# Regrouping side work of the second MLP, and a changed start of the attention

### What does this kernel compute?

```python
# attention: q, k, v are (2, 8, 768, 64), n_sink = 4, window = 128
keep = (pos[None, :] < n_sink) | ((rel >= 0) & (rel < window))
scores = np.where(keep, q @ k.T / sqrt(64), -1e9)
a = np.exp(scores - scores.max(-1)); a = a / (a.sum(-1) + 1e-9)
x = (a @ v)                          # regrouped to 1536 x 512
# first MLP: w_in 512 x 2048, w_out 2048 x 512
h = x @ w_in
g = (a0 + a1*h + a2*h*h + a3*h**3) / (1 + |b0|*|h| + |b1|*h*h + 1e-6)
x = g @ w_out
# second MLP, same shapes
h = x @ w_in2
out = (h / (1 + np.exp(-1.702 * h))) @ w_out2
```

### Which lines change?

In the second MLP, the low part of the weight sums of pair q + 1 is made in pair q's turn instead of two pairs ahead, on GpSimd and, for the high part, on ScalarE. VectorE's token sums and low parts are cut into smaller pieces in other places, and the products wait for the pieces that they read. One of the eight parts of `down_pair` goes between p_3 and p_4. At the start, q and k of the first unit are loaded over the queues of SyncE and ScalarE, the sinks are loaded by 4 loads that spread a row over 32 partitions each instead of 24 loads after a zero fill, `v_ex` is filled later, and TensorE transposes the identity 10 times before and 6 times after the first transposes.

```diff
             for c in range(3):
-                load_qk(0, c)
+                for h in range(2):
+                    sp.dma_start(q_nat[:, 2 * c:2 * c + 2, h, :], q_h[h, :, 2 * c:2 * c + 2, :]).then_inc(qk_loaded[c], 16)
             load_v(0)
+            for i in range(SINK):
+                sp.dma_start(v_snk[i:P:SINK, :, :, :].rearrange("p u h d -> p (u h) d"),
+                             v_sinks[i].to_broadcast([P // SINK, 2 * UNITS, D])).then_inc(v_snk_loaded, 16)
...
-            sp.wait_ge(snk_zeros, 1)
-            for j in range(2):
-                load_sinks(sp, j)
...
             for q in range(ALL_PAIRS):
                 if q == 0:
-                    wi_low(1)
+                    wi_low(1, 0)
+                    wi_low(1, 1)
                     wo_low(FT - 3)
-                if q == 1:
-                    wo_low(FT - 2)
-                    wo_low(FT - 1)
+                elif q + 1 < ALL_PAIRS:
+                    wi_low(q + 1, 1)
                 if q + 2 < ALL_PAIRS:
                     wi_sums(q + 2)
-                    wi_low(q + 2)
+                    wi_low(q + 2, 0)
+                if q in (1, 2):
+                    wo_low(FT - 3 + q)
...
+            def keep_busy(times):
+
+                for _ in range(times):
+                    pe.transpose(PT_bank[1][:, 0:P], ident[:, :], ident[:, :])
+
             pe.wait_ge(ident_ready, 1)
+            keep_busy(10)
             transpose_qk(0, 0)
+            keep_busy(6)
...
             def p_1(q):
...
-                        pe.wait_ge(xs_lo, 4 * (q // PAIR))
+                        pe.wait_ge(xs_lo, 7 * (q // PAIR) - 2)
...
             def p_7(q):
                 pe.wait_ge(m16_ready, q + 1)
+                if q and q % PAIR == 0:
+                    pe.wait_ge(xs_lo, 7 * (q // PAIR) - 1)
...
             def p_4(q):
                 pe.wait_ge(c22_ready, q + 1)
+                if q and q % PAIR == 0:
+                    pe.wait_ge(xs_lo, 7 * (q // PAIR))
...
                 p_3(q)
+                if q:
+                    down_pair(q - 1, DOWN[0:1])
                 p_4(q)
                 if q == 0:
                     down(FT - 1, LAST + FT - 1, TB - 1)
                 else:
-                    down_pair(q - 1)
+                    down_pair(q - 1, DOWN[1:])
...
+            load_first_k(0)
             sc.preload_act_table_set("natural_log_exp_and_others")
-            act.wait_ge(snk_zeros, 1)
-            for j in range(2, NQ - 2):
-                load_sinks(act, j)
+            load_first_k(1)
+            load_first_k(2)
             qk_high(0, 0)
...
                 if q == 1:
                     take_x2(TB - 1)
-                    wo_high(FT - 2)
-                    wo_high(FT - 1)
+                if q in (1, 2):
+                    wo_high(FT - 3 + q)
...
                 sc.activation(sg[:, 0, 0:HALF], a_bank[:, 0:HALF], ACT.Sigmoid, scale=GATE_SLOPE).then_inc(sg11_ready, 1)
+                if q and q + 1 < ALL_PAIRS:
+                    wi_high(q + 1, 1)
...
-                if q + 2 < ALL_PAIRS:
-                    wi_high(q + 2, 1)
-                if t + 1 < TB and p in (2, 3, 4, 5):
-                    xs_high(t + 1, p - 2)
+                if t + 1 < TB and p in (3, 4, 5, 6):
+                    xs_high(t + 1, p - 3)
...
-            ve.memset(v_snk[:, :, :, :], 0.0).then_inc(snk_zeros, 1)
             ve.memset(v_ex[:, :, :, :].bitcast(F32), 0.0).then_inc(vx_zeros, 1)
...
                 ve.tensor_tensor(m16[:, :], c_bank[:, 0:HALF], p1[:, :], ALU.add).then_inc(m16_ready, 1)
+                if t and p == 0:
+                    xs_low(t, T4)
...
+                if t + 1 < TB:
+                    if p == 3:
+                        x_sum(t + 1, T1)
+                    if p == 4:
+                        x_sum(t + 1, T2)
+                    if p in (5, 6, 7):
+                        xs_low(t + 1, (B11, B22, T2)[p - 5])
                 dve.wait_ge(g2_hi, q + 1)
                 dve.wait_ge(gate_ready, q + 1)
                 ve.tensor_tensor(G2[q % 2][:, LO, :, :], sg[:, :, :], G2[q % 2][:, HI, :, :].bitcast(F32), ALU.subtract).then_inc(g2_lo, 1)
-                if t + 1 < TB and p in (2, 3):
-                    x_sums(t + 1, p - 2)
-                if t + 1 < TB and p in (3, 4, 5, 6):
-                    xs_low(t + 1, p - 3)
+                if t + 1 < TB:
+                    if p == 3:
+                        x_sum(t + 1, T3)
+                    if p == 4:
+                        x_sum(t + 1, T4)
+                    if p in (5, 6, 7):
+                        xs_low(t + 1, (B21, T1, T3)[p - 5])
```

More of the change, by code:

```diff
@@ L67, in attention_and_two_mlps @@
     v_h = v.rearrange("b h (n p) d -> (b h) p n d", p=P)
-    v_sinks = v.rearrange("b h s d -> s (b h) d")[0:SINK]
+    v_sinks = [v.rearrange("b h s d -> s (b h) d")[i:i + 1] for i in range(SINK)]
     w_up = [w.rearrange("(k p) (f m) -> f p k m", p=P, m=P) for w in (w_in, w_in2)]
@@ L203, in attention_and_two_mlps @@
         consts = sem("consts")
-        snk_zeros = sem("snk_zeros")
         pad_zeros = sem("pad_zeros")
@@ L293, in attention_and_two_mlps @@
         STEPS = TB * FT
-        CONSTS = 14
+        MASKS = 12
+        CONSTS = MASKS + 2
         X_PARTS = ((0, N), (N, S))
@@ L303, in slot_of @@
             return g % RING
[L305 to L309, removed]
         def mask_of(n):
@@ L373, in _ @@
             load_w(1)
[L374 to L378, removed]
             for u in range(UNITS - 1):
@@ L384, in _ @@
                 reload_qk(u + 2, 1)
+                if u == 0:
+                    sp.wait_ge(vs_ready, 2)
+                    sp.wait_ge(vx_zeros, 1)
+                    for j in range(NQ - 2):
+                        rows = slice(j * STEP_ROWS, (j + 1) * STEP_ROWS)
+                        sp.dma_start(v_ex[rows, j, :, :].bitcast(F32), v_sp[rows, :, :, :].rearrange("p u h d -> p u (h d)").bitcast(F32)).then_inc(vx_loaded, 16)
                 reload_qk(u + 2, 2)
@@ L510, in wi_sums, with wi_low @@
                 g.tensor_tensor(s4, a12, s2, ALU.subtract).then_inc(ws_made, 1)
-            def wi_low(q):
+            def wi_low(q, part):
                 slot = q % 2
                 hi, lo = (WR[:, slot, j, :, :, :].rearrange("p i k m -> p (i k m)") for j in (HI, LO))
-                pool.wait_ge(wi_hi, 3 * q + 2)
-                g.tensor_tensor(lo[:, 0:N], stage[:, slot, 0:N], hi[:, 0:N].bitcast(F32), ALU.subtract)
-                g.tensor_tensor(lo[:, N:N + HALF], stage[:, slot, 3 * HALF:], hi[:, N:N + HALF].bitcast(F32), ALU.subtract)
+                if part == 0:
+                    pool.wait_ge(wi_hi, 3 * q + 2)
+                    g.tensor_tensor(lo[:, 0:N], stage[:, slot, 0:N], hi[:, 0:N].bitcast(F32), ALU.subtract)
+                    g.tensor_tensor(lo[:, N:N + HALF], stage[:, slot, 3 * HALF:], hi[:, N:N + HALF].bitcast(F32), ALU.subtract)
+                    return
                 pool.wait_ge(wi_hi, 3 * q + 3)
@@ L595, in _ @@
                 if f == 13:
-                    wi_low(0)
+                    wi_low(0, 0)
+                    wi_low(0, 1)
             for q in range(ALL_PAIRS):
                 if q == 0:
-                    wi_low(1)
+                    wi_low(1, 0)
+                    wi_low(1, 1)
                     wo_low(FT - 3)
-                if q == 1:
-                    wo_low(FT - 2)
-                    wo_low(FT - 1)
+                elif q + 1 < ALL_PAIRS:
+                    wi_low(q + 1, 1)
                 if q + 2 < ALL_PAIRS:
                     wi_sums(q + 2)
-                    wi_low(q + 2)
+                    wi_low(q + 2, 0)
+                if q in (1, 2):
+                    wo_low(FT - 3 + q)
         @block.tensor
@@ L812, in p_4, with down_part, down_pair @@
                 pe.wait_ge(c22_ready, q + 1)
+                if q and q % PAIR == 0:
+                    pe.wait_ge(xs_lo, 7 * (q // PAIR))
                 product(c_bank, q, A22, T4, False).then_inc(p4_done, 1)
[L815 to L831, removed]
+            def down_part(q, j, i):
+                t, p, f = q // PAIR, q % PAIR, 2 * (q % PAIR) + i
+                if (j, i) == (0, 0):
+                    pe.wait_ge(g2_hi, q + 1)
+                    pe.wait_ge(g2_lo, q + 1)
+                    if t == 0:
+                        pe.wait_ge(wo_lo, 2 * p + 2)
+                if p == 0 and i == 0:
+                    if t == 0:
+                        pe.wait_ge(y_taken, 4 * (TB - 1) + j + 1)
+                    else:
+                        pe.wait_ge(out_taken[j % 2], 2 * (t - 1) + j // 2 + 1)
+                return three(y_bank[j][:, :], G2[q % 2][:, HI, i, j * P:(j + 1) * P], G2[q % 2][:, LO, i, j * P:(j + 1) * P],
+                             W[:, 1, f, HI, :], W[:, 1, f, LO, :], f == 0, f == FT - 1)
+            def down_pair(q, parts):
+                for j, i in parts:
+                    last = down_part(q, j, i)
```

(52 more changed lines are left out.)

### What does the profiler show before the change?

The page is one execution under the profiler, slowest core; times in us unless marked ns, Lnnn a source line. Parts: engine busy times, 40 slices in busy tenths (PEclk is TensorE's granted clock), DMA queues, the critical chain, the costliest instruction groups (busy, mean ns, idle before and its releaser), DMA issues. The chain is left out here.

```text
span 662.0 us, 10711 instructions
## 1 busy us (share of the span) xinstructions
PE 638.8 (97%) x3672; PEld 547.6 (83%) x3672; DVE 481.4 (73%) x956; ACT 427.4 (65%) x820; POOL 365.5 (55%) x406
## 2 busy tenths in 40 slices
PE   5999999999999999999999999989999899999998
PEld 4788888878888888888888888879898789898996
DVE  6788989688888888888888875676655766554443
ACT  4798898788886766667789876444545353544432
POOL 5468666544440000000237869979978789878730
PEclk9999999999999999999999999999999999999999
DMA  5743354132231000000111122111213111231101
GB/s 121 173 90 73 85 114 108 33 96 96 96 95 33 0 1 1 0 1 32 33 48 49 49 69 76 53 44 32 65 54 106 59 37 33 65 121 38 33 1 63
DMA packets 80949, 39.36 MB, mean 59 GB/s; under 512 B 42368, under 2 KB 75136, under 8 KB 80896
## 3 DMA queue, kind: packets, MB, share of 16 engines
q1 hardware_dynamic: 80080, 38.49, 20.9%
q10 hardware_dynamic: 816, 0.20, 0.1%
HBM read 35.00 MB, written 3.15 MB: 58 GB/s over the span
## 5 line engine op out<-in xcount | busy, mean ns | idle before, releaser
L613 PE MATMUL bank<-XS,WR 128*128 128x256 f32 x336 | 97.0, 289 | 8.1 <-DVE m L1336 6.2
L493 POOL TENSOR_TENSOR W<-wo_st,W 128x512 fp32r<-128x512 f32 x16 | 21.5, 1347 | 146.9 <-ACT W L1033 146.9
L614 PE MATMUL bank<-XS,WR 128*128 128x256 f32 x336 | 94.9, 282 | 0.0
L615 PE MATMUL bank<-XS,WR 128*128 128x256 f32 x336 | 94.9, 282 | 0.0
L613 PE MATMUL bank<-G,W 128*128 128x512 f32 x192 | 75.9, 395 | 0.9 <-ACT X L919 0.9
L613 PE MATMUL bank<-X,W 128*128 128x512 f32 x192 | 76.1, 396 | 0.0
L613 PE MATMUL bank<-W,G 128*128 128x512 f32 x192 | 75.5, 393 | 0.0
L615 PE MATMUL bank<-X,W 128*128 128x512 f32 x192 | 75.5, 393 | 0.0
L614 PE MATMUL bank<-W,G 128*128 128x512 f32 x192 | 75.4, 393 | 0.0
L615 PE MATMUL bank<-G,W 128*128 128x512 f32 x192 | 75.4, 393 | 0.0
L615 PE MATMUL bank<-W,G 128*128 128x512 f32 x192 | 75.3, 392 | 0.0
(11 more groups left out here) (145 smaller groups left out, 1822.3 us busy)
## 6 DMA issues: line engine op xcount, KB each, us to landing
stage<-in_moe_w_in_dram SPq DMA_DIRECT2D x64, 256.0 KB, 3.0
stage<-in_moe_w_out_dram SPq DMA_DIRECT2D x16, 256.0 KB, 3.1
wo_st<-in_moe_w_out_dram SPq DMA_DIRECT2D x16, 256.0 KB, 2.6
q_nat<-in_q_dram SPq DMA_DIRECT2D x48, 64.0 KB, 2.2
k_nat<-in_k_dram SPq DMA_DIRECT2D x48, 64.0 KB, 2.2
v_nat<-in_v_dram SPq DMA_DIRECT2D x16, 192.0 KB, 3.1
out_dram<-out SPq DMA_DIRECT2D x6, 256.0 KB, 3.8
out_dram<-h SPq DMA_DIRECT2D x3, 256.0 KB, 3.2
```

Of the source, the lines that this page charges most:

```text
L493: g.tensor_tensor(W[:, 1, f, LO, :], wo_st[:, f % 2, :], W[:, 1, f, HI, :].bitcast(F32), ALU.subtract).then_inc(wo_lo, 1)
L613: pe.matmul(o, wh, mh, start=start, stop=False, skip_group_check=skip)
L614: pe.matmul(o, wh, ml, start=False, stop=False, skip_group_check=skip)
L615: return pe.matmul(o, wl, mh, start=False, stop=stop, skip_group_check=skip)
```

### What were the times without the change?

| | |
|---|---|
| median of three runs | 666.63 us |
| profiled execution, its own time | 664.45 us |
| its span in the trace | 662.0 us |
| TensorE busy | 638.8 us, 97% |
| VectorE busy | 481.4 us, 73% |
| ScalarE busy | 427.4 us, 65% |
| GpSimd busy | 365.5 us, 55% |

### Faster or slower?

Faster: a run takes 2.5% less time than it did.

| | before | after |
|---|---|---|
| median of four runs | 666.27 us (665.46 to 668.42) | 649.84 us (649.16 to 650.68) |
| profiled execution, its own time | 664.45 us | 649.81 us |
| its span in the trace | 662.0 us | 647.7 us |
| TensorE busy | 638.8 us, 97% | 635.2 us, 98% |

The ratio is 0.9749, with a 95% interval of 0.9723 to 0.9775: 16.4 us less, where 8.4 us were forecast. The spans differ by 14.3 us.

What follows compares the result with a forecast made beforehand. The prediction took TensorE, busy 97% of the span, as the bound, leaving only its idle time and slow start to save. Terms: -6.2 + 1.7 - 1.4 - 1.8 - 0.7 = -8.4 us, so 658.2 us, range 653.5 to 662.5.

Steps and rivals of the forecast that it cites:

- the three places of the gain: Two second-MLP stalls -6.2 us, the wait for p1's copy -1.4 us, the kernel's start -1.8 and -0.7 us.
- The two stalls in the second MLP: Before a pair's S3 product: both 3.1 us TensorE waits, caused by VectorE's 3.37 us low part, go: -6.2 us.
- The T4 piece: Between m16 and n15: half of 3.37 us holds n15 and S4 about 0.85 us at two block starts: +1.7 us.
- The wait for ScalarE's copy of p1: Second MLP: the 1.9 us wait should mostly go, as one weight rounding leaves that stretch: -1.4 us.
- an earlier first rounding of q and k: Kernel start: two queues and sink loads away put ScalarE's first rounding near 4.9 us: -1.8 us.
- a faster matmul rate: Kernel start: identity transposes may bring the faster transpose rate (0.27 instead of 0.42 us) earlier: -0.7 us.
- attention behind it shifts as one: Attention after the first q and k rounding was to move earlier by the same -1.8 us.
- GpSimd's low parts of the weights coming late: Slower side, second MLP: 0.6 us late in 20 pairs adds 12 us, 670 us; slower by over 0.5%: 0.06.

### Why the prediction fell short by half

The direction was right, and so were the three places of the gain. The size was wrong: 8.4 us were forecast and 16.4 us measured. The main cause of the gain is VectorE's regrouping: alone, it took the kernel from 667.06 to 658.01 us, 9.05 of the 16.4 us, where the forecast had 4.5 us for it. Second is the start, 4.7 us alone (667.11 to 662.45 us), where the forecast had 2.5 us. The rest of the second MLP made 3.1 us, where the forecast had 1.4 us.

- **The two stalls in the second MLP, forecast -6.2 us.** The mechanism was right: VectorE's 3.37 us low part stood before the sum m16, which TensorE waits for, and with the work in smaller pieces both stalls of 3.1 us went. The size was off. The step that failed was to price a stall by its length in one trace. Side by side the traces give 3.4 us each, 6.8 us for both. With the stalls left in and only the start changed, the granted clock of TensorE fell to 0.50 of full speed (1.2 of 2.4 GHz) behind the second one and to 0.66 behind the first, averaged over five microseconds, and the stalls cost 2.6 and 1.4 us more. In the execution that the prediction was read from, the clock stayed at 1.00, and it was the quickest of before: 664.45 us, against 665.46 us and more for the others. Regrouping alone was worth 2.3 us more by the timed executions than these 6.8 us. That the fallen clock makes up these 2.3 us is likely but not shown: no timed execution of before was traced, and their mean granted clock (0.987 to 0.995) can also come from falls at the start. The falls behind the stalls fit the Trainium skill: its page "TensorE: Matmul & The Clock Gate", Part 1, says that the clock is throttled by default and that activity of TensorE releases it.
- **The T4 piece, forecast +1.7 us.** This low part now stands between m16 and the sum n15, which TensorE needs next, at two block starts. It took 1.45 us and TensorE waited 0.2 us for n15 at each; side by side the traces show 0.8 us lost in all. The step had taken half of a 3.37 us operation as a delay that TensorE bears in full. With VectorE's regrouping alone, T4's piece included, TensorE waited for n15 at no block start.
- **The wait for ScalarE's copy of p1, forecast -1.4 us.** Of the 1.9 us of waits, both in the first pairs, nothing was left, and pairs 0 to 3 gained 2.5 us. The whole change of the second MLP, with the start as before, took 654.91 us, 3.1 us less than VectorE's regrouping alone, so the new order of GpSimd and ScalarE and the moved part of the down-projection gave more than the wait. The trace puts 2.5 us of this into the first pairs and about 0.05 us into every later one. Each of those had a small gap at its last product (two matmuls 0.18 to 0.19 us apart instead of 0.12 us), which VectorE's regrouping alone leaves as it is and which is gone after the whole change, where a part of the down-projection runs before that product; which of the two edits is worth how much was not run separately.
- **The start, forecast -1.8 us for an earlier first rounding of q and k and -0.7 us for a faster matmul rate.** The first rounding came nearly as forecast (5.17 us, where about 4.9 us was expected). What failed is "attention behind it shifts as one". ScalarE had a second wait that the forecast missed: 2.13 us for the sink loads, until it could split the sinks at 19.79 us, with VectorE and TensorE behind it. The shift is 1.5 us at the first rounding of q and k, 2.7 us at the third (12.74 to 10.01 us), 4.6 us behind the sinks' split of both kernels and 5.1 us from 60 us on. Without the identity transposes the changed kernel took 651.13 us, 1.3 us more by the medians and 0.9 us more in the trace, so the faster matmul rate is the small part, about as forecast, and the other edits of the start (q and k over two queues, the sinks in 4 loads, `v_ex` filled later) are worth 4.2 us of the 5.1 us. How these divide was not run apart. With the old sink loads put back into the changed kernel, behind ScalarE's new loads of k, it took 657.5 us, 7.7 us more, and ScalarE's first rounding came at 9.14 us; this shows what such loads can hold up, not what they cost in the kernel before, where the first rounding came at 6.67 us.
- **GpSimd's low parts of the weights coming late, which the forecast named as the way to a slower kernel.** It did not happen: no wait of TensorE for the weights' low parts is in the trace after. GpSimd now waits 27.5 us in all for ScalarE's rounding of the weight sums, and none of it reaches TensorE.

### What carries over to other kernels?

Before a stall is priced by its length in a trace, compare the profiled execution with the timed ones: here it was quicker than all of them (664.45 us against 665.46 us and more), and taking the stalls away was worth 9.05 us where the trace had 6.8 us. A mean granted clock over the whole execution does not say where the clock fell; the clock in the stretch behind the stall does. A long operation of a side engine that stands before a short one on the chain is best cut into pieces that fit the engine's own waits. For an earlier start, follow each engine past its first operation: here the shift grew by 1.9 us across the second wait, for loads queued much later, where the first rounding alone came 1.5 us earlier.

### What did the runs show of the hardware?

- The same 3.1 us wait of TensorE can or cannot cost a spell at half clock: behind two such waits the granted clock was 0.66 and 0.50 over five microseconds in one execution and 1.00 both times in another. Stalls of 2.0 and 2.1 us were followed by 1.00 in the one execution traced. What decides it, no run here tells.
- The rate of matmuls can be half where the granted clock reads 1.00: in the kernel before that column shows 1.00 for the first 20 us, while the 128-column transposes are 0.21 us apart there and 0.11 us apart at 60 us. The trace holds no record of the clock before 28.6 us, where the rate rises, so the 1.00 before it was not measured, and the mean of 1.000 leaves the slow start out. At the start, read the rate from the rows.
- With 16 identity transposes and the first four real ones, and nothing else before, the transposes at 6.95 us ran at the fast rate (0.27 us against 0.42 us); it had fallen again at 13.11 us (0.42 us), after waits of 0.28 and 0.90 us, and was back at 16.56 us. The Trainium skill's page "TensorE: Matmul & The Clock Gate" says in Part 4, PE-mode transpose, that the full clock does not engage for the transpose mode; this trace shows the rate rise behind nothing but transposes, so the measurement decides here.
